# One loop for TensorE's groups 1 to 3 in a three-stage attention and expert kernel, with tiles turned in pairs into two banks

## The chip, the cores and the metric

The kernel runs on one core of a Trainium2 chip. The metric is the device time of one execution in microseconds; the runs are compared by their median. A profiled execution is a separate one, and its trace is what the rows below come from.

## What is computed

The reference has three stages on 4,608 tokens (8 batches of 576) with 512 features:

```python
# 1: decayed linear attention without softmax, 8 heads of 64
scores = scale * (q @ k.T);  ret = scores * Dmat;  x = ret @ v
# 2: soft mixture of experts, 32 slots, 8 experts of 4 slots
logits = x @ phi
d = softmax of logits over the tokens;  slot_input = d.T @ x
slot_out[e] = relu(slot_input[e] @ w1[e]) @ w2[e]
c = softmax of logits over the slots;   x = c @ slot_out
# 3: a gated feed-forward
a = x @ w1;  b = x @ w2;  out = ((a * b) @ w3) @ w_out
```

The change lies in the first stage and in the part of the second that is interleaved with it.

## The kernel before

The tokens are cut into 4 groups (two batches each, `GROUPS`) of 9 tiles of 128 tokens (`TILES`). TensorE (PE in the profile) sets the order of everything. Its program is written out by hand in `group(g)`, and each other engine has a `group(g)` of its own that follows the same order through semaphores. There is no scheduler: what stands in the code is the order on the engine.

For a tile `t` of group `g`, PE does `scores` (L684: products of keys and queries, one tile ahead), `through_state` (L704: the contribution of all earlier tiles), `through_scores` (L718: masked scores by values) and `state` (L733: the running sum of keys by values). VectorE (DVE) masks the scores and scales the result into `x_t`, which lies with features on the partitions. GpSimd (POOL) scales the values. The soft mixture needs x with tokens on the partitions too, so each tile is turned on PE: `turn_x` (L747) makes four 128x128 transposes into one PSUM bank, `X_NAT`, and ScalarE (ACT) copies the bank to `x_nat` (`copy_x`, L1045). A turn therefore waits until the tile before has been copied. After a group come `logits` (L758), `turn_softmax` (L767, L772) and `dispatch` (L782), which PE does while it is in blocks 0, 1 and 3 of the next group.

Where a group's tiles are turned is given by a table, one list for each block `t` of the group; the last entry of a list is turned at the end of the block, the entries ahead of it between `through_state` and `through_scores`. Tile 8 is turned in the next group, behind its first scores:

```python
TURNS = [[], [], [], [0], [1, 2], [3, 4], [5], [6], [7]]
```

The loads of q, k and v go through four slots in SBUF, three of `pkg_sb` and one of `unit_a`. SyncE (SP) issues them in order: for each tile first the keys (L447, behind the wait for the old tile's scores), then the queries (L451, behind the wait for the old tile's output), then keys and values in natural order (L456, behind its state), and behind each tile half a megabyte of weights for later stages (L462, L469). The slot is found by

```python
def place_of(g, t):
    return (g * TILES + t) % SLOTS_IN
```

All four groups are written out on every engine. The third stage is not: there `chunks` makes a hardware loop (`Fori`) of three passes over two chunks each, on every engine, PE included (L1018). Between the two lies the `fold` of w3 and w_out (L827), whose first step waits for ACT (L1094, L1095: `split_hi`) and POOL (L624, L626).

The program of PE, with each float32 product counted as the two passes that it makes (each a weight load and a matmul), has 8,253 instructions: 7,794 up to the loop of the third stage, 238 in that loop, 221 behind it.

Of the kernel before, what the change touches and what calls it, by code (L numbers as in the profile page):

```python
# [34 lines left out]
P = 128  # L35
# [4 lines left out]
GROUPS = BATCH // 2  # L40
# [38 lines left out]
def build(nc, pkg, consts, phi, units, fold_w, out, c_rows):  # L79
    ctx = ExitStack()  # L80
    with ctx:
# [145 lines left out]
        decay_ready = sem("decay_ready")  # L227
        phi_loaded = sem("phi_loaded")
        fold_loaded = sem("fold_loaded")
        q_loaded = [sem(f"q_loaded{i}") for i in range(SLOTS_IN)]  # L230
        k_loaded = [sem(f"k_loaded{i}") for i in range(SLOTS_IN)]
        natural_loaded = [sem(f"natural_loaded{i}") for i in range(SLOTS_IN)]
# [78 lines left out]
        final_copied = sem("final_copied")  # L311
        stored = [sem(f"stored{i}") for i in range(4)]

        def place_of(g, t):
            return (g * TILES + t) % SLOTS_IN

        def loads_of(g, t):
            return ((g * TILES + t) // SLOTS_IN + 1) * 16

        def tile_sb(g, t):  # L320
            n = place_of(g, t)
# [51 lines left out]
        NTILES = GROUPS * TILES  # L373


        TURNS = [[], [], [], [0], [1, 2], [3, 4], [5], [6], [7]]

        def chunks(engine, step):

# [26 lines left out]
        def slot_used(n, at):  # L406

            return (feat_used, n * 4 + (at + 1)) if at < 4 else (final_ready, (n + 1) * CHUNK)

        def is_first(g):  # L410

            return isinstance(g, int) and g == 0

        def nat_used(g, t):

            g0, t0 = divmod(g * TILES + t - SLOTS_IN, TILES)
            if t0 == TILES - 1:
                return out_ready, g0 * TILES + t0 + 1
            return state_ready, g0 * STATES + t0 + 1
# [18 lines left out]
        def _(sp):  # L438
            def load_tile(g, t):
                tile, again = g * TILES + t, not (is_first(g) and t < SLOTS_IN)  # L440
                src = pkg[tile]
                rows = lambda lo, n: src[P * lo:P * (lo + n)].rearrange("(p c) -> p c", p=P)
                if again:

                    sp.wait_ge(scores_ready[0], 2 * (tile - SLOTS_IN + 1))
                    sp.wait_ge(scores_ready[1], 2 * (tile - SLOTS_IN + 1))
                sp.dma_start(tile_sb(g, t)[:, D:2 * D], rows(0, D)).then_inc(k_loaded[place_of(g, t)], 16)  # L447
                if again:

                    sp.wait_ge(out_ready, tile - SLOTS_IN + 1)  # L450
# [60 lines left out]
                sp.dma_start(unit(u), units[u].rearrange("(p c) -> p c", p=P)).then_inc(unit_loaded[places[u]], 16)  # L511

            for u in range(6, UNITS):
                if 6 <= u < 9:

                    sp.wait_ge(state_ready, GROUPS * STATES + (u - 8))
# [148 lines left out]
        def _(pe):  # L665
            mm = nc.tensor.matmul

            def scores(g, t):
# [5 lines left out]
                if not first:  # L674

                    pe.wait_ge(masked, g * (2 * TILES) + 2 * t)
                for a in range(PAIRS):
                    for odd in range(2):
                        rows = slice(HD * odd, HD * (odd + 1))
                        for half in range(2):  # L680

                            later = half == (0 if a >= 2 else 1)
                            lo = HD if later and not first else 0
                            last = mm(psum[HD * half:HD * (half + 1), odd, P * a + lo:P * (a + 1)],  # L684
                                      k_t(g, t)[rows, a, HD * half:HD * (half + 1)], q_t(g, t)[rows, a, lo:P],
                                      start=True, stop=True)
                            if a == PAIRS - 1:
                                last.then_inc(scores_ready[odd], 1)
# [6 lines left out]
            def through_state(g, t):  # L695


                pe.wait_ge(x_t_ready, g * TILES + t)
                pe.wait_ge(state_copied, g * STATES + t)
                n = P // 2 if t == SEAM else P  # L700
                for a in range(PAIRS):
                    for odd in range(2):
# [35 lines left out]
            def turn_x(g, t):  # L738
# [1 line left out]
                if is_first(g) and t == 0:  # L740
                    pe.wait_ge(const_late_loaded, 16)
                pe.wait_ge(x_t_ready, g * TILES + (t + 1))
                if not (is_first(g) and t == 0):

                    pe.wait_ge(x_nat_ready, g * TILES + t)
                for a in range(PAIRS):
                    last = nc.tensor.transpose(psum[:, X_NAT, P * a:P * (a + 1)],  # L747
                                               x_t[:, a, P * t:P * (t + 1)], ident)
                last.then_inc(x_turned, 1)

# [12 lines left out]
            def turn_softmax(g):  # L763

                pe.wait_ge(exp_ready, g + 1)
                for i in range(SUBS):
                    last = nc.tensor.transpose(psum[:, MISC, 96 * i:96 * (i + 1)],  # L767
                                               exp_t[:, P * i:P * (i + 1)], ident96)
# [19 lines left out]
            def group(g):  # L788
                scores(g, 0)
                if not is_first(g):  # L790
                    turn_x(g - 1, TILES - 1)
                    logits(g - 1)
                for t in range(TILES):
                    if t < TILES - 1:
                        scores(g, t + 1)
                    if t > 0:
                        through_state(g, t)
                    for turned in TURNS[t][:-1]:
                        turn_x(g, turned)
# [7 lines left out]
                    for turned in TURNS[t][-1:]:  # L807
                        turn_x(g, turned)

            group(0)  # L810
            pe.wait_ge(phi_loaded, 16)
            for g in range(1, GROUPS):
                group(g)

            def fold_part(n):
# [69 lines left out]
                    if n is not None:  # L885
                        fold_part(n)

            turn_x(GROUPS - 1, TILES - 1)
            logits(GROUPS - 1)

            pe.wait_ge(masked, 2 * NTILES)
# [137 lines left out]
        def _(act):  # L1029
# [10 lines left out]
            def copy_x(g, t):  # L1040
                act.wait_ge(x_turned, g * TILES + (t + 1))
                if t == 0 and not is_first(g):

                    act.wait_ge(sums_ready, g)
                copy(x_nat[:, t, :], psum[:, X_NAT, :]).then_inc(x_nat_ready, 1)  # L1045

            def exp_logits(g):

# [14 lines left out]

            def group(g):
                if not is_first(g):
                    copy_x(g - 1, TILES - 1)
                    exp_logits(g - 1)
                for t in range(TILES):
                    for turned in TURNS[t][:-1]:
                        copy_x(g, turned)  # L1070
                    if t < STATES:
                        copy_state(g, t)
                    for turned in TURNS[t][-1:]:
# [41 lines left out]

            g = GROUPS - 1
            split_hi(0)
            copy_x(g, TILES - 1)
            split_hi(1)
            exp_logits(g)  # L1120
            copy_exp(g)
# [430 lines left out]
```

## Time and profile before

| | us |
|---|---|
| median of 3 runs | 393.46 (391.28 to 394.27) |
| the profiled execution | 392.05 |
| its span from first to last instruction | 390.3 |
| PE busy | 369.6 (95% of the span) |
| POOL, DVE, ACT busy | 165.2, 159.4, 128.2 |
| mean granted TensorE clock | 0.996 of full speed |

The profile counts an engine as busy only while it does work; register, branch, semaphore and DMA-issuing instructions are not counted. In the chain of work that ended last, a piece names the engine, what is written, the line and the number of instructions; "issue" is time in which the engine waited for nothing that the profile shows. In the chain a float32 product counts as several instructions, and some of those that run side by side are left out.

### The profile page before, as it was taken

To read this page: it belongs to the slowest core of one execution; us is meant where nothing else is said; L and a number is where in the kernel's file an instruction comes from. 1 tells how busy PE (TensorE), PEld (TensorE's weight loads), DVE (VectorE), ACT (ScalarE), POOL (GpSimd) and SP (SyncE) were. 2 spreads that over 40 slices of the span, in tenths; PEclk is the share of its full clock that TensorE was granted. 3 is DMA by queue.
4 is the path that set the end of the run, shared out by engine and by line. 5 is a ranking of instruction groups with operands and counts; after the bars stand their busy time and mean duration, and the time that the engine had idled before them with its cause. 6 is when DMAs were issued, how large, how long until landed. Compare 5 with 4: busy or idle time off the path is not lost.

```text
span 390.3 us, 10222 instructions
## 1 busy us (share of the span) xinstructions
PE 369.6 (95%) x4215; PEld 276.1 (71%) x4215; DVE 159.4 (41%) x274; ACT 128.2 (33%) x248; POOL 165.2 (42%) x161
## 2 busy tenths in 40 slices
PE   2999999998999999999999999699899999999996
PEld 2887686876777687555656554478788888888885
DVE  1554475455545464350031002778733332233320
ACT  1022313221323144322252222421733454534442
POOL 1563232223222330753555550776745554545530
PEclk9999999999999999999999999989999999999999
DMA  7996999899899978779899970265406655556322
GB/s 247 395 365 230 398 392 391 310 395 389 312 371 336 393 279 338 280 256 417 348 419 422 419 303 2 41 166 155 131 23 223 225 200 186 189 170 234 117 107 107
DMA packets 37884, 104.25 MB, mean 267 GB/s; under 512 B 3988, under 2 KB 6484, under 8 KB 34004
## 3 DMA queue, kind: packets, MB, share of 16 engines
q1 hardware_dynamic: 37844, 103.66, 71.6%
q8 instruction: 32, 0.52, 0.5%
q14 instruction: 8, 0.07, 0.0%
HBM read 93.32 MB, written 10.32 MB: 266 GB/s over the span
## 4 chain that ended last, share of the span: by engine, by line
PE 90%; DVE 3%; issue 2%; DMA 1%; ACT 1%; POOL 1%; SPq 1%; DVEq 0%; ACTq 0%
PE psum L1018 27%; PE psum L827 12%; PE psum L718 10%; PE psum L684 8%; PE psum L842 7%; PE psum L747 5%; PE psum L983 5%; PE psum L704 4%; PE psum L733 4%; PE psum L782 3%; PE psum L758 2%; DMA pkg_sb<-in_tiles 1%; DVE pair_lo L1393 1%; DVE pair_sum L1379 1%; PE psum L952 1%
## 5 line engine op out<-in xcount | busy, mean ns | idle before, releaser
L650 POOL TENSOR_TENSOR feat<-c_sb 128x512 f32<-128x512 f32 x45 | 56.5, 1266 | 47.5 <-PE psum L1018 46.0
L1219 DVE TENSOR_TENSOR weights_t<-psum,const_sb 128x512 f32<-128x512 f32 x72 | 46.3, 684 | 32.0 <-PE psum L684 32.0
L591 POOL TENSOR_TENSOR pkg_sb<-pkg_sb,const_sb 128x512 f32<-128x512 f32 x27 | 28.2, 1043 | 70.1 <-DMA pkg_sb<-in_tiles 70.1
L1018 PE MATMUL psum<-m_hi,feat_hi 128*128 128x512 f32 x144 | 56.0, 389 | 0.0
L1018 PE MATMUL psum<-m_lo,feat_hi 128*128 128x512 f32 x144 | 56.0, 389 | 0.0
L1018 PE MATMUL psum<-m_hi,feat_lo 128*128 128x512 f32 x144 | 56.0, 389 | 0.0
L428 DVE TENSOR_TENSOR feat_lo<-feat,feat_hi 128x512 fp32r<-128x512 f32 x32 | 24.0, 749 | 63.3 <-ACT feat_hi L1163 62.2
L1163 ACT CAST feat_hi<-feat 128x512 fp32r<-128x512 f32 x45 | 27.6, 622 | 38.6 <-POOL feat L650 38.6
L624 POOL TENSOR_TENSOR w_lo<-fold_raw,w_hi 128x512 fp32r<-128x512 f32 x16 | 20.7, 1296 | 44.4 <-ACT wo_hi L1095 44.4
L1037 ACT COPY state_sb<-psum 128x256 f32<-128x256 f32 x32 | 11.9, 373 | 74.2 <-PE psum L733 74.2
L684 PE MATMUL psum<-pkg_sb 64*64 64x128 f32 (+1 forms) x864 | 28.1, 267 | 7.3 <-DMA pkg_sb<-in_tiles 6.9
L1235 DVE TENSOR_TENSOR x_t<-psum,x_decay 128x512 f32<-128x512 f32 x36 | 24.8, 689 | 22.0 <-PE psum L718 21.8
L718 PE MATMUL psum<-weights_t,pkg_sb 128*64 128x128 f32 x432 | 30.7, 284 | 1.2 <-issue 1.2
L1045 ACT COPY x_nat<-psum 128x512 f32<-128x512 f32 x36 | 21.1, 586 | 32.1 <-PE psum L747 30.0
L684 PEld LDWEIGHTS psum<-pkg_sb 64*64 64x64 f32 x864 | 22.7, 142 | 12.4 <-issue 9.0
L1018 PEld LDWEIGHTS psum<-m_lo,feat_hi 128*128 128x128 f32 x144 | 27.0, 188 | 5.6
L1018 PEld LDWEIGHTS psum<-m_hi,feat_hi 128*128 128x128 f32 x144 | 27.0, 188 | 5.6
L1018 PEld LDWEIGHTS psum<-m_hi,feat_lo 128*128 128x128 f32 x144 | 27.0, 188 | 5.6
L1199 ACT COPY out_sb<-psum 128x512 f32<-128x512 f32 x36 | 21.2, 589 | 21.5 <-PE psum L1018 19.5
L718 PEld LDWEIGHTS psum<-weights_t,pkg_sb 128*64 128x64 f32 x432 | 23.7, 140 | 4.5 <-issue 3.9
L827 PE MATMUL psum<-wo_hi,w_hi 128*128 128x512 f32 x64 | 26.5, 414 | 0.3 <-POOL wo_lo L626 0.3
L827 PE MATMUL psum<-wo_lo,w_hi 128*128 128x512 f32 x64 | 25.0, 391 | 0.0
(138 smaller groups left out, 572.9 us busy)
## 6 DMA issues: line engine op xcount, KB each, us to landing
pkg_sb<-in_tiles SPq DMA_DIRECT2D x59, 256.0 KB, 6.3
pkg_sb<-in_tiles SPq DMA_DIRECT2D x23, 512.0 KB, 7.1
c_sb<-c_rows SPq DMA_DIRECT2D x45, 256.0 KB
unit_a<-in_units SPq DMA_DIRECT2D x11, 1024.0 KB, 11.0
unit_x<-in_units SPq DMA_DIRECT2D x9, 1024.0 KB, 7.8
out<-out_sb SPq DMA_DIRECT2D x36, 256.0 KB, 2.1
fold_raw<-in_fold SPq DMA_DIRECT2D x12, 512.0 KB, 6.8
unit_a<-in_units SPq DMA_DIRECT2D x12, 512.0 KB, 7.8
```

The lines of the kernel that those rows point to most:

```text
L428: engine.tensor_tensor(feat_lo[:, k, :], feat[:, k, :], feat_hi[:, k, :].bitcast(F32), ALU.subtract).then_inc(done, 1)
L591: nc.gpsimd.tensor_tensor(v_nat(g, t).rearrange("p (h d) -> p h d", h=HEADS), v_nat(g, t).rearrange("p (h d) -> p h d", h=HEADS), decay.un ...
L650: nc.gpsimd.tensor_tensor(feat[:, k, :], c_sb[:, s, x, :], c_sb[:, s, y, :], ALU.mult).then_inc(feat_ready, 1)
L684: last = mm(psum[HD * half:HD * (half + 1), odd, P * a + lo:P * (a + 1)], k_t(g, t)[rows, a, HD * half:HD * (half + 1)], q_t(g, t)[rows, a ...
L718: last = mm(out_of(a, odd), v_nat(g, t)[:, HD * h:HD * (h + 1)], weights_t[:, (2 * t + odd) % 4, P * a:P * (a + 1)], start=(t == 0 and a < ...
L827: last = mm(psum[:, f, :], a[:, w % 2, P * f:P * (f + 1)], b[:, w % 2, :], start=(j == 0 and m == 0), stop=(j == FT - 1 and m == 2))
L842: last = mm(psum[SLOTS * e:SLOTS * (e + 1), bank, :], lhs, unit(u)[:, D * e:D * (e + 1)], start=(k == 0 and (r == 0 or u < 16)), stop=(k = ...
L1018: last = mm(psum[:, OUT + b, :], x, y, start=(at == 0 and m == 0), stop=(at == 4 and m == 2))
L1163: copy(feat_hi[:, ORDER[at], :], feat[:, ORDER[at], :]).then_inc(feat_hi_ready, 1)
L1199: copy(out_sb[:, b, :], psum[:, OUT + b, :]).then_inc(final_copied, 1)
L1219: tt(weights_t[:, (2 * t + odd) % 4, :].rearrange("p (k b n) -> p k b n", k=2, b=2), psum[:, odd, :].rearrange("p (k b n) -> p k b n", k=2 ...
L1235: tt(x_t[:, :, P * t:P * (t + 1)].rearrange("p (r b) n -> p r b n", r=2), psum[:, OUT_T:OUT_T + 2, 0:2 * P].rearrange("p r (b n) -> p r b ...
```

## The change

PE's groups 1 to 3 become a hardware loop with the group number in a register; group 0 stays written out, and so do all groups on the other engines. For that, three things change with it.

- A PE instruction in the loop must name the same SBUF address in each pass. The slots of the tiles no longer run on through the groups but are given by a table, the same in each group. A slot is so reused after 3, 4 or 5 tiles where it was always 4: tile 4 follows tile 1 in slot 1, tile 7 follows tile 4 there, and tile 1 of the next group follows tile 7.
- The waits compare with a register. Register instructions work the counts out, and a semaphore instruction carries the wait ahead of `scores` and `through_state` (`tile_begun`, for which nothing waits).
- Tiles are turned two in a row at the end of blocks 4, 5 and 6, into two banks, `X_NAT` and `MISC` in turn, so that the second of a pair need not wait for the copy of the first. Tile 6 is turned in block 7, and tiles 7 and 8 as a pair behind the next group's first scores. A turn now waits for the copy of two tiles before.

The core of the diff:

```diff
+        PLACE = (0, 1, 2, 3, 1, 0, 2, 1, 3)
+
         def place_of(g, t):
-            return (g * TILES + t) % SLOTS_IN
+            return PLACE[t]
...
-        TURNS = [[], [], [], [0], [1, 2], [3, 4], [5], [6], [7]]
+        TURNS = [[], [], [], [], [0, 1], [2, 3], [4, 5], [6], []]
+        TURNED_LATE = (TILES - 2, TILES - 1)
...
+        def turn_bank(t):
+            return psum[:, X_NAT if t % 2 == 0 else MISC, :]
...
                 if not first:
 
                     pe.wait_ge(masked, g * (2 * TILES) + 2 * t)
+                if not isinstance(g, int):
+
+                    pe.sem_inc(tile_begun, 1)
...
                 pe.wait_ge(x_t_ready, g * TILES + (t + 1))
-                if not (is_first(g) and t == 0):
-
-                    pe.wait_ge(x_nat_ready, g * TILES + t)
+                if t >= 2:
+
+                    pe.wait_ge(x_nat_ready, g * TILES + t - 1)
+                elif not is_first(g):
+                    pe.wait_ge(x_nat_ready, g * TILES)
+                    if t == 1:
+                        pe.wait_ge(sums_copied, g)
                 for a in range(PAIRS):
-                    last = nc.tensor.transpose(psum[:, X_NAT, P * a:P * (a + 1)],
+                    last = nc.tensor.transpose(turn_bank(t)[:, P * a:P * (a + 1)],
                                                x_t[:, a, P * t:P * (t + 1)], ident)
...
                 if not is_first(g):
-                    turn_x(g - 1, TILES - 1)
+                    for t in TURNED_LATE:
+                        turn_x(g - 1, t)
                     logits(g - 1)
...
             group(0)
             pe.wait_ge(phi_loaded, 16)
-            for g in range(1, GROUPS):
+            with pe.Fori(1, GROUPS) as g:
                 group(g)
```

Counted as above, PE's program shrinks to 5,134 instructions: 1,469 up to the loop of the groups, 1,620 in it (1,544 weight loads and matmuls, 75 register and semaphore instructions, the branch), and 2,045 behind it.

PE's order before at the end of group 0 (blocks 7 and 8; groups 1 and 2 end alike); the names in brackets are the semaphores that an instruction waits for:

```order
L718 MATMUL psum<-weights_t,unit_a 64x128 [waits v_ready,masked]
L718 MATMUL psum<-weights_t,unit_a 64x128 x7
L733 MATMUL psum<-unit_a 64x64 x8
L747 MATMUL psum<-const_sb,x_t 128x128 [waits x_nat_ready,x_t_ready]
L747 MATMUL psum<-const_sb,x_t 128x128 x3
L704 MATMUL psum<-pkg_sb,state_sb 64x128 [waits state_copied,x_t_ready]
L704 MATMUL psum<-pkg_sb,state_sb 64x128 x7
L718 MATMUL psum<-weights_t,pkg_sb 64x128 [waits v_ready,masked]
L718 MATMUL psum<-weights_t,pkg_sb 64x128 x7
L747 MATMUL psum<-const_sb,x_t 128x128 [waits x_nat_ready,x_t_ready]
L747 MATMUL psum<-const_sb,x_t 128x128 x3
```

The first L747 turns tile 6, the second tile 7. The same place now is the end of the loop's body: block 8 ends without a turn, a register instruction counts the group up, the branch goes back to the loop's start, and behind it stands the pair of late turns for the last group:

```order
L729 MATMUL psum<-unit_a,state_sb 64x128 [waits state_copied]
L729 MATMUL psum<-unit_a,state_sb 64x128 x7
L737 REGISTER_ALU
L738 REGISTER_ALU [waits masked]
L743 MATMUL psum<-weights_t,unit_a 64x128 [waits v_ready]
L743 MATMUL psum<-weights_t,unit_a 64x128 x7
L841 REGISTER_ALU
L841 COMPARE_AND_BRANCH
L776 MATMUL psum<-const_sb,x_t 128x128 [waits x_nat_ready,x_t_ready]
L776 MATMUL psum<-const_sb,x_t 128x128 x3
L776 MATMUL psum<-const_sb,x_t 128x128 [waits x_nat_ready,x_t_ready]
L776 MATMUL psum<-const_sb,x_t 128x128 x3
```

The turn of tile 7 has left block 8 and stands ahead of tile 8's. Block 4 of group 1 had a turn ahead of L718 and one behind L733:

```order
L704 MATMUL psum<-pkg_sb,state_sb 64x64 [waits state_copied,x_t_ready]
L704 MATMUL psum<-pkg_sb,state_sb 64x64 x7
L747 MATMUL psum<-const_sb,x_t 128x128 [waits x_nat_ready,x_t_ready]
L747 MATMUL psum<-const_sb,x_t 128x128 x3
L718 MATMUL psum<-weights_t,pkg_sb 64x128 [waits v_ready,masked]
L718 MATMUL psum<-weights_t,pkg_sb 64x128 x7
L733 MATMUL psum<-pkg_sb 64x64 x8
L747 MATMUL psum<-const_sb,x_t 128x128 [waits x_nat_ready,x_t_ready]
L747 MATMUL psum<-const_sb,x_t 128x128 x3
L684 MATMUL psum<-unit_a 64x128 [waits masked,q_loaded3,k_loaded3]
```

In the loop both stand behind `state`, and the tiles are 0 and 1 instead of 1 and 2:

```order
L721 REGISTER_ALU [waits x_t_ready]
L729 MATMUL psum<-pkg_sb,state_sb 64x64 [waits state_copied]
L729 MATMUL psum<-pkg_sb,state_sb 64x64 x7
L738 REGISTER_ALU [waits masked]
L743 MATMUL psum<-weights_t,pkg_sb 64x128 [waits v_ready]
L743 MATMUL psum<-weights_t,pkg_sb 64x128 x7
L758 MATMUL psum<-pkg_sb 64x64 x8
L776 MATMUL psum<-const_sb,x_t 128x128 [waits x_nat_ready,x_t_ready]
L776 MATMUL psum<-const_sb,x_t 128x128 x3
L776 MATMUL psum<-const_sb,x_t 128x128 [waits sums_copied,x_nat_ready,x_t_ready]
L776 MATMUL psum<-const_sb,x_t 128x128 x3
```

ACT's order before, from the last groups' state copies to the first steps of the fold (L1037 copies the state, L1045 a turned tile, L1094 and L1095 split w3 and w_out):

```order
L1037 COPY state_sb<-psum 128x256 [waits state_ready,out_ready]
L1045 COPY x_nat<-psum 128x512 [waits x_turned] x2
L1094 CAST w_hi<-fold_raw 128x512 [waits x_t_ready,out_ready,fold_loaded]
L1095 CAST wo_hi<-fold_raw 128x512
L1045 COPY x_nat<-psum 128x512 [waits x_turned]
```

Of the two copies ahead of the split the second is tile 7's. Now it stands behind the first split, with that of tile 8:

```order
L1067 COPY state_sb<-psum 128x256 [waits state_ready,out_ready]
L1075 COPY x_nat<-psum 128x512 [waits x_turned]
L1123 CAST w_hi<-fold_raw 128x512 [waits x_t_ready,out_ready,fold_loaded]
L1124 CAST wo_hi<-fold_raw 128x512
L1075 COPY x_nat<-psum 128x512 [waits x_turned] x2
```

So the first split has one copy less ahead of it, the second split one more.

## Rows read from the trace of the kernel before

**Rows 1.** The page: busy time of PE, and the chain by engine.

```profile
PE 369.6 (95%) x4215; PEld 276.1 (71%) x4215; DVE 159.4 (41%) x274; ACT 128.2 (33%) x248; POOL 165.2 (42%) x161
...
PE 90%; DVE 3%; issue 2%; DMA 1%; ACT 1%; POOL 1%; SPq 1%; DVEq 0%; ACTq 0%
```

**Rows 2.** The chain in order of time, first stage: start us, us, what.

```profile
23.83 0.14 issue
...
28.89 1.29 issue
30.19 0.45 PE psum L704 x7
...
88.97 0.82 PE psum L684 x22
...
94.08 1.18 issue
95.26 0.27 PE psum L718
...
107.07 0.82 PE psum L684 x22
...
113.12 0.65 issue
...
126.49 0.40 PE psum L767 x3
...
131.17 0.63 issue
131.80 0.44 PE psum L704 x6
```

**Rows 3.** Busy time between the second and third wait (stretch, length, engines, clock, DMA share, GB/s).

```profile
30.18:94.08 63.90, 63.63 (x1376) 49.99 (x1376) 35.85 (x59) 17.33 (x38) 17.72 (x18) 1.00 0.95 356
```

**Rows 4.** The page: the queue that brings PE's code (packets, MB, share of 16 engines).

```profile
q8 instruction: 32, 0.52, 0.5%
```

**Rows 5.** The chain: the third stage with its loop of three passes.

```profile
280.99 106.09 PE psum L1018 x468
```

**Rows 6.** The chain: turns and the pieces around them, and eight transposes in a row.

```profile
92.58 0.48 PE psum L704 x16
...
100.11 0.28 PE psum L704 x16
100.38 0.59 PE psum L747 x4
...
117.83 0.63 PE psum L747 x4
...
187.88 0.95 PE psum L853 x8
```

**Rows 7.** SP's DMA issues around the loads of tiles 4 and 5 of group 2.

```profile
84.94 0.33 SPq L451 DMA_DIRECT2D pkg_sb<-in_tiles  x1
...
87.90 0.33 SPq L451 DMA_DIRECT2D unit_a<-in_tiles  x1
```

**Rows 8.** L451: the issue at 84.9 alone, then the issue at 68.7 alone.

```profile
DMA to landing us min/median/max: 5.1/5.1/5.1
...
DMA to landing us min/median/max: 2.6/2.6/2.6
```

**Rows 9.** The chain: scores of tile 4 in group 2, and the end of the groups.

```profile
91.76 0.82 PE psum L684 x22
...
153.29 0.60 PE psum L747 x4
...
154.39 0.62 ACT w_hi L1094
...
158.27 3.01 PE psum L827 x12
```

**Rows 10.** The page: DVE's scaling of a tile into x_t.

```profile
L1235 DVE TENSOR_TENSOR x_t<-psum,x_decay 128x512 f32<-128x512 f32 x36 | 24.8, 689 | 22.0 <-PE psum L718 21.8
```

More of the change, by code:

```diff
@@ L229, in build @@
         fold_loaded = sem("fold_loaded")
+        tile_begun = sem("tile_begun")
         q_loaded = [sem(f"q_loaded{i}") for i in range(SLOTS_IN)]
@@ L312, in build, with tile_before @@
         stored = [sem(f"stored{i}") for i in range(4)]
+        PLACE = (0, 1, 2, 3, 1, 0, 2, 1, 3)
         def place_of(g, t):
-            return (g * TILES + t) % SLOTS_IN
+            return PLACE[t]
         def loads_of(g, t):
-            return ((g * TILES + t) // SLOTS_IN + 1) * 16
+            return (g * PLACE.count(PLACE[t]) + (PLACE[:t].count(PLACE[t]) + 1)) * 16
+        def tile_before(g, t):
+            same = [n for n in range(t) if PLACE[n] == PLACE[t]]
+            if same:
+                return g, same[-1]
+            return g - 1, max(n for n in range(TILES) if PLACE[n] == PLACE[t])
         def tile_sb(g, t):
@@ L414, in nat_used @@
         def nat_used(g, t):
-            g0, t0 = divmod(g * TILES + t - SLOTS_IN, TILES)
+            g0, t0 = tile_before(g, t)
             if t0 == TILES - 1:
@@ L443, in load_tile @@
                 if again:
-                    sp.wait_ge(scores_ready[0], 2 * (tile - SLOTS_IN + 1))
-                    sp.wait_ge(scores_ready[1], 2 * (tile - SLOTS_IN + 1))
+                    g0, t0 = tile_before(g, t)
+                    used = g0 * TILES + t0 + 1
+                    sp.wait_ge(scores_ready[0], 2 * used)
+                    sp.wait_ge(scores_ready[1], 2 * used)
                 sp.dma_start(tile_sb(g, t)[:, D:2 * D], rows(0, D)).then_inc(k_loaded[place_of(g, t)], 16)
                 if again:
-                    sp.wait_ge(out_ready, tile - SLOTS_IN + 1)
+                    sp.wait_ge(out_ready, used)
                 sp.dma_start(tile_sb(g, t)[:, 0:D], rows(D, D)).then_inc(q_loaded[place_of(g, t)], 16)
@@ L513, in _ @@
             for u in range(6, UNITS):
-                if 6 <= u < 9:
-                    sp.wait_ge(state_ready, GROUPS * STATES + (u - 8))
+                if u == 6:
+                    sp.wait_ge(state_ready, GROUPS * STATES - 2)
+                if u == 7:
+                    sp.wait_ge(state_ready, GROUPS * STATES)
                 if u == 9:
@@ L699, in through_state @@
                 pe.wait_ge(state_copied, g * STATES + t)
+                if not isinstance(g, int):
+                    pe.sem_inc(tile_begun, 1)
                 n = P // 2 if t == SEAM else P
@@ L765, in turn_softmax @@
                 pe.wait_ge(exp_ready, g + 1)
+                pe.wait_ge(x_nat_ready, g * TILES + TILES - 1)
                 for i in range(SUBS):
@@ L797, in group @@
                         through_state(g, t)
-                    for turned in TURNS[t][:-1]:
-                        turn_x(g, turned)
                     through_scores(g, t)
@@ L806, in group @@
                         dispatch(g - 1)
-                    for turned in TURNS[t][-1:]:
+                    for turned in TURNS[t]:
                         turn_x(g, turned)
@@ L886, in fold @@
                         fold_part(n)
-            turn_x(GROUPS - 1, TILES - 1)
+            for t in TURNED_LATE:
+                turn_x(GROUPS - 1, t)
             logits(GROUPS - 1)
@@ L1044, in copy_x @@
                     act.wait_ge(sums_ready, g)
-                copy(x_nat[:, t, :], psum[:, X_NAT, :]).then_inc(x_nat_ready, 1)
+                copy(x_nat[:, t, :], turn_bank(t)).then_inc(x_nat_ready, 1)
             def exp_logits(g):
@@ L1065, in group @@
                 if not is_first(g):
-                    copy_x(g - 1, TILES - 1)
+                    for t in TURNED_LATE:
+                        copy_x(g - 1, t)
                     exp_logits(g - 1)
                 for t in range(TILES):
-                    for turned in TURNS[t][:-1]:
-                        copy_x(g, turned)
                     if t < STATES:
                         copy_state(g, t)
-                    for turned in TURNS[t][-1:]:
+                    for turned in TURNS[t]:
                         copy_x(g, turned)
@@ L1117, in _ @@
             split_hi(0)
-            copy_x(g, TILES - 1)
+            for t in TURNED_LATE:
+                copy_x(g, t)
             split_hi(1)
```

## The prediction

> **What bounds the kernel now.** I read the busy times and the chain by engine first: PE works 95% of the span and carries 90% of the chain, and 2% of it is "issue", time without a releaser [rows 1]. So a change counts by what it adds to or takes from PE's own sequence. I then read the chain in order of time through the first stage, up to 153.29 [rows 9]. It is a row of PE pieces with few holes: waits without a releaser of 0.14, 1.29, 1.18, 0.65 and 0.63 us [rows 2], 3.89 us in sum.
>
> Where these five stand is the key. Counted in the built program, the first PE instruction behind each is number 706, 962, 3,778, 4,546 and 5,314, always 194 more than a multiple of 256. The stretch between the second and third wait shows it: 1,376 weight loads, 1,376 matmuls [rows 3] and the 64 semaphore instructions of the program are 2,816, or 11 times 256. PE's code comes over a DMA queue of its own in 32 packets, 0.52 MB [rows 4], 16 KB each, 64 bytes for each of 256 instructions. So the waits are for code. The DMA engines are at a share of 0.95 in that stretch [rows 3], and a packet of code stands in line with the loads of the tiles.
>
> How long does code take? The second late piece was entered by PE at 23.97, where the first wait ended, and the next was there at 30.19: 6.22 us [rows 2]. The other three were entered, by counting back 256, inside the pieces that start at 88.97, 107.07 and 126.49, near 89.2, 107.8 and 126.6, and their successors ran at 95.26, 113.77 and 131.80 [rows 2]: 6.0, 6.0 and 5.2 us. I read it as code asked for one piece ahead: a piece runs about 5 us here, so most requests just make it and these did not. They average 5.9 us.
>
> **Turns in pairs.** A single turn costs 0.59 us in the chain, the late one 0.63 [rows 6]. Before, a group has eight of the first kind and one of the second, 5.35 us; the one ahead of L718 in block 4 shortens L704 from 0.48 to 0.28 [rows 6], which makes 5.15. Eight transposes in a row take 0.95 [rows 6]; a pair is just that. Now a group has four pairs and a single turn, 3.80 + 0.59 and 0.04 for the late place: 4.43. That is 0.72 us less in each group, 2.9 us for four, all on PE and so on the path. If a pair cost what two turns do, 1.18, a group would have 5.35 against 5.15, +0.8 in all: this is the upper bound, -2.9 the lower, and I take -2.9, since the row of eight is the same instruction in the same shape. The second bank makes the second turn free of the wait for ACT's copy. ACT's two copies, L1045, then run in a row ahead of the next state copy, with the whole next block of PE to do it in, so they cost nothing; without that room the next `through_state` would wait up to one copy.
>
> **The end of the groups.** Before, ACT copied tile 7 ahead of the first split of w3; PE turned that tile at 153.29, the split began at 154.39 and the fold on PE at 158.27 [rows 9]. Now the split waits only for the last x_t. That is ready some 0.3 us earlier, by 153.29 plus DVE's 0.69 us for a tile [rows 10] and a few hundredths each way. PE has room for both late turns and the logits ahead of the fold. I take -0.3, between -0.6 and 0.
>
> **Register and semaphore instructions.** The body has 75, where a group before has some 36. In the third stage's loop the same kinds are passed without a hole: 468 matmuls in 106.09 us [rows 5]. There an instruction comes every 0.11 us (936 weight loads and matmuls), here every 0.023 (63.90 us over 2,816 [rows 3]), so some may show when PE's queue is short. Lower bound 0; upper bound 39 more in each of three groups at the mean of 0.023, 2.7 us. I take 0.5, near the third-stage row, as most stand where PE has a whole piece of work queued.
>
> **The slots.** Tile 4 now takes the place of tile 1, three tiles back. In group 2 its queries were issued at 84.94, as soon as tile 0's output was there, and landed 5.1 us later, 1.7 us ahead of its scores at 91.76 [rows 7 to 9]. Now they wait for tile 1's output, the point at which tile 5's queries went out at 87.90 [rows 7]. With 5.1 us they would land 1.3 us late; with 2.6, as when SP had been held up and little was in line [rows 8], 1.2 us early. SP will be held up here for a block, with only the keys issued, so I take the second row: 0, and up to 1.3 us in each of three groups, 3.9, for the range. Tile 7 and the next tile 1 have a block with turns, or the logits, for cover. Queued behind tile 4's wait on SP are its values, a weight load and tile 5; these have the dispatch's time more before they are needed. The later wait of unit 7 holds up only weights of the second stage, which PE reads behind the fold's first steps: 0.
>
> **The jump.** This is what decides. The loop starts at instruction 1,469 and ends at 3,088; by the same offset of 194, pieces of code begin at 1,474 and 3,010. So the start lies five instructions before the end of its piece, and the body touches eight pieces, with a ninth asked for ahead. Which are still held when the branch goes back? The third stage answers in part: the program has 32 such boundaries up to its end and 32 packets were fetched [rows 4], so its two jumps (238 instructions over a boundary at 7,874) fetched nothing anew, and no hole is seen [rows 5]. With the piece ahead, that is three pieces held. No row shows eight or nine. I take it that the target, seven pieces back, is gone. Then PE stands with empty hands from the last matmul of block 8 until the code comes, for what a late request costs in PE's time, 5.9 us: in the rows above it had a piece of work to do meanwhile, here it has none. Two jumps: +11.7. The ends are 2.6 us each, the quickest load of queries [rows 8], and, if the five instructions' piece and the one behind it come one after the other, twice 5.9: +5.2 to +23.4. I stay at one wait each, as the groups' ends are as crowded with loads as the places of rows 2.
>
> Here the Trainium skill speaks, in "Runtime: NRT & Kernel Launch", section "Instruction fetch mechanics", with two rules that part. PE has room for 2,048 instructions, it says, refilled in blocks of 256; the body has 1,620, so by that it would seem to fit, and the sum would be that of the first rival below. It also says that only two blocks are held and that a taken branch to any other must fetch before anything runs; that gives the jumps their price. The trace disagrees with the two blocks in the third stage, whose packets [rows 4] show no second fetch.
>
> **The sum.** -2.9 - 0.3 + 0.5 + 0 + 11.7 = +9.0. Code that comes late inside a group stays as it is: the pieces are fetched again in each pass. Against the profiled execution's 392.05 (span 390.3 and 1.75 around it) that gives 401.1. The median of the runs is 393.46, 1.4 above that execution, so I give the time on its footing: 402.5.
>
> **Rivals.** First, that all of the body is held. Then the jumps cost nothing, as in the third stage, and the code of groups 2 and 3 is never late: 1.18 + 0.65 + 0.63 = 2.5 us less [rows 2]. The sum is -2.9 - 0.3 + 0.5 - 2.5 = -5.2, or 388.3. For it speaks that both jumps of the third stage were free and that nothing shows a limit at three; against it that this body is seven times as long. It decides from the number of pieces held: nine, or eight if the piece asked for ahead does not push out the oldest. This is the case that ends faster, chance 0.32.
>
> Second, the target is fetched anew but the pieces between stay. The waits within groups 2 and 3 go (-2.5), and the jump costs between 2.6, if the loads have drained by then, and 5.9: 393.4 to 400.0. For it speaks that the third stage kept its pieces through a jump. Chance 0.17, about half of it within 1% of before.
>
> Third, the two pieces at the loop's start come one after the other, because the second is asked for only when the first is entered. The second wait costs 2.6 to 5.9 more per jump: 407.7 to 414.2. Chance 0.13. The forecast itself has 0.38, which also takes the smaller ways to lose, such as late queries for tile 4; with its own unknowns it reaches from 396.0 (both jumps at 2.6) to some 408 (the upper bounds of the slots or of the turns).
>
> **How the numbers follow.** About 1%, 4 us, is what can be told from no change. Faster by more than that, below 389.5: 0.32, the first rival. Within it, to 397.4: half of the second and a little of the forecast, 0.10. Slower: 0.58. The range runs from 386.5, a little under the first rival, to 409.0, and leaves out the upper part of the third and little else.
>
> **What would show it.** The profile after should have, if I am right, two waits without a releaser or DMA, 4 to 7 us each, between the last L743 of block 8 and the next L706, at the ends of groups 1 and 2. The packets of code tell how much was fetched: the program now has 20 boundaries, so 20 packets mean the first rival, 22 to 24 the second, and some 35, as the eight pieces come again in each of two passes, the forecast. Two waits of 8 us or more say the third. The pairs are right if eight pieces of L776 take 0.95 to 1.0 in the chain; the slots, if no L706 behind the start waits for a DMA; the register instructions, if no other hole has come into the groups. I am wrong if more pieces are held than I believe, or if the offset of 194 moves by five or more, which would put the loop's start into the next piece.

## The result: 4% slower, by one of the two jumps

The changed kernel takes 409.22 us, median of four runs (405.79 to 411.27); the kernel before, in four runs beside it, 393.38 (391.28 to 394.27). The ratio is 1.040, 95% interval 1.035 to 1.044. The prediction was 402.5, with a range from 386.5 to 409.0, so the median lies 0.2 above the range's upper end and 6.7 above the forecast. The profiled execution took 407.85 (span 406.1) against 392.05 (span 390.3): +15.8 us.

The page of the kernel after: busy time of PE, the granted clock in 40 slices of about 10 us, the queue that brings PE's code, and the chain by engine.

```profile
PE 368.1 (91%) x4215; PEld 275.9 (68%) x4215; DVE 159.9 (39%) x274; ACT 126.7 (31%) x248; POOL 167.0 (41%) x161
...
PEclk9999999999995899999999999999999999999999
...
q8 instruction: 29, 0.48, 0.5%
...
PE 84%; issue 6%; DVE 3%; DMA 2%; SPq 1%; ACT 1%; POOL 1%; DVEq 0%; ACTq 0%
```

PE does the same work as before in nearly the same busy time (368.1 against 369.6 us [rows 1]), but "issue", time without a releaser, went from 2% to 6% of the chain. The code's packets fell only from 32 [rows 4] to 29, though the program now has 20 boundaries of a piece of code (256 instructions) where it had 32. And the clock has one dip, in the two slices from about 122 to 142 us.

The chain of the kernel after in order of time (start us, us, what), around the first jump back at 80.78 and the second at 115.97. The last work of a pass is L743 of block 8, the first of the next is L706.

```profile
77.39 0.70 DVE x_t L1265
78.09 0.41 issue
78.50 0.66 PE psum L776 x4
...
79.76 1.02 PE psum L743 x16
80.78 0.82 PE psum L706 x22
81.60 1.07 PE psum L776 x8
82.67 2.71 PE psum L787 x24
...
114.95 1.02 PE psum L743 x16
115.97 6.93 issue
122.90 0.44 PE psum L706
123.35 4.82 issue
128.17 1.55 PE psum L706 x20
129.72 1.96 PE psum L776 x8
131.67 3.90 PE psum L787 x24
```

The two jumps could not be more different. The first costs nothing: L743 ends at 80.78 and L706 begins there. At the second PE stands for 6.93 us, gets through the five instructions up to the boundary in 0.44, and stands for another 4.82. Behind that, the same pieces take longer than behind the first jump: L776 x8 takes 1.96 instead of 1.07, L787 x24 3.90 instead of 2.71.

Busy time around the second jump: the stretch before it, the hole, the 7.40 us behind it, and what follows (stretch, length, the engines PE, PEld, DVE, ACT, POOL with their instructions, granted clock, DMA share, GB/s).

```profile
105.00:115.97 10.97, 10.94 (x240) 9.43 (x235) 5.08 (x8) 3.86 (x8) 3.13 (x3) 1.00 1.01 388
115.97:128.17 12.20, 0.45 (x3) 0.18 (x2) 0.69 (x1) 0.00 (x0) 2.08 (x2) 0.68 0.88 322
128.17:135.57 7.40, 7.40 (x67) 4.10 (x69) 1.29 (x2) 1.17 (x2) 1.04 (x1) 0.60 0.02 8
135.57:145.00 9.43, 9.32 (x266) 8.51 (x267) 7.13 (x12) 2.49 (x7) 0.00 (x0) 1.00 0.44 139
```

PE was busy for 0.45 of 12.20 us, and in the stretch behind, the mean granted clock is 0.60 of full speed, between the two levels of 1.2 and 2.4 GHz; then it is 1.00 again. The DMA engines, fully loaded up to the jump, run dry while PE stands (0.88 over the hole, a share of 0.02 behind it); each load of a tile waits for PE to be done with an older one.

The other holes of the first stage and its end, same view:

```profile
50.53 2.83 issue
...
58.19 1.34 issue
...
71.31 0.77 issue
...
154.38 1.66 issue
...
161.03 1.44 issue
...
175.24 2.98 PE psum L856 x12
```

The fold starts at 175.24, where it started at 158.27 [rows 9]: +16.97 us. The stages behind it, from there to the end of the span, took 230.9 us instead of 232.0. The first stage's difference comes to this:

| term | working | us |
|---|---|---|
| second jump | 6.93 + 4.82 | +11.75 |
| first jump | no hole | 0 |
| slower clock behind it | L706 0.44 + 1.55 - 0.82, L776 1.96 - 1.07, L787 3.90 - 2.71, the second value of each from the first jump or a usual block | +3.25 |
| other waits for code | 9.1 against 3.9 before [rows 2] | +5.2 |
| turns | -0.63 in each of three groups, -0.48 in the last, whose late turns lie behind its end | -2.4 |
| end of the last group | 170.54 to 175.24 is 4.70, against 153.29 to 158.27 [rows 9] | -0.3 |
| first loads in group 0 | PE goes on at 16.43, before at 17.23 | -0.8 |
| sum | against +16.97 | +16.7 |

The 9.1 are the five issue rows of the last fence, 8.04 in all, two short ones, 0.34 and 0.05, and 0.67 ahead of the turn at 78.50. There the chain names DVE's x_t, but that turn takes tile 6, whose x_t had been made a block earlier. What stands just in front of it is the boundary to the body's eighth piece: L743's end at 77.37 and 0.46 for L758 make 77.83, not 78.50. The trace's DMA records fit this: a packet of code began at 76.13 and took 1.09. All of these lie in groups 0, 1 and 3. Group 2, the loop's second pass, has no wait for code up to its jump; before, groups at this place had 1.18 and 0.65 [rows 2].

So of the packets, 20 are the boundaries of the program and nine are extra: the target of the second jump, the piece behind the body's last one, and the seven other pieces of the body. The second pass had no packet of code up to its jump, the third fetched everything. In the stretch of 12.20 us behind the jump the queue view, from 116 to 128 us, has three:

```profile
q8 instruction: 3, 0.05, 2.6%
```

They began at 118.21, 118.40 and 125.77. The packets themselves took 1.54, 2.25 and 1.11 us, so most of the two waits lies before a packet begins and behind its end.

### The profile page after: what moved, and what is told of

It reads as the page before. It is cut to its first block, busy times and chain, and to the rows that moved or that the text cites. A ratio compares the mean times of both kernels' runs of the same rounds, so it can differ in the third digit from the quotient of the medians.

```text
span 406.1 us, 10342 instructions
## 1 busy us (share of the span) xinstructions
PE 368.1 (91%) x4215; PEld 275.9 (68%) x4215; DVE 159.9 (39%) x274; ACT 126.7 (31%) x248; POOL 167.0 (41%) x161
## 4 chain that ended last, share of the span: by engine, by line
PE 84%; issue 6%; DVE 3%; DMA 2%; SPq 1%; ACT 1%; POOL 1%; DVEq 0%; ACTq 0%
PE psum L1048 26%; PE psum L856 11%; PE psum L743 9%; PE psum L706 7%; PE psum L871 7%; PE psum L776 5%; PE psum L1013 4%; PE psum L729 4%; PE psum L758 3%; PE psum L812 3%; PE psum L787 2%; DMA unit_a<-in_tiles 2%; DVE pair_sum L1409 1%; PE psum L982 1%; DVE pair_lo L1423 1%
## 5 line engine op out<-in xcount | busy, mean ns | idle before, releaser
L610 POOL TENSOR_TENSOR pkg_sb<-pkg_sb,const_sb 128x512 f32<-128x512 f32 x28 | 29.2, 1042 | 70.5 <-DMA pkg_sb<-in_tiles 70.5
L706 PE MATMUL psum<-pkg_sb 64*64 64x128 f32 (+1 forms) x896 | 29.9, 267 | 20.3 <-issue 14.0
L706 PEld LDWEIGHTS psum<-pkg_sb 64*64 64x64 f32 x896 | 23.8, 141 | 28.6 <-issue 21.9
L743 PE MATMUL psum<-weights_t,pkg_sb 128*64 128x128 f32 x448 | 31.4, 284 | 0.0
L743 PEld LDWEIGHTS psum<-weights_t,pkg_sb 128*64 128x64 f32 x448 | 24.6, 139 | 4.2 <-issue 3.3
L1075 ACT COPY x_nat<-psum 128x512 f32<-128x512 f32 x36 | 19.7, 589 | 24.5 <-PE psum L776 22.9
L657 POOL TENSOR_TENSOR pair_v<-ab_ext 128x128 f32<-128x128 f32 (+2 forms) x32 | 18.3, 606 | 17.2 <-DVE ab_ext L1429 15.4
```

Source lines behind the costliest of these rows:

```text
L610: nc.gpsimd.tensor_tensor(v_nat(g, t).rearrange("p (h d) -> p h d", h=HEADS), v_nat(g, t).rearrange("p (h d) -> p h d", h=HEADS), decay.un ...
L743: last = mm(out_of(a, odd), v_nat(g, t)[:, HD * h:HD * (h + 1)], weights_t[:, (2 * t + odd) % 4, P * a:P * (a + 1)], start=(t == 0 and a < ...
```

## Experiments

The medians below are each against the kernel before on the same chip: 394.58 us for e1 to e4, 395.23 for e5 to e7 and e10, 395.82 for e8 and e9. Ratios have their 95% intervals. "Filler" means semaphore instructions of PE ahead of group 0, which do nothing but move all code behind them.

### The jumps: the same code written out (e1)

```diff
-            with pe.Fori(1, GROUPS) as g:
+            for g in range(1, GROUPS):
                 group(g)
```

> The changed kernel with the groups written out again on TensorE (new slots and pairs stay). If the loss is the jump, its two waits of 11.8 us and the clock that falls behind them (3.3 us) go: about 392 to 394. If the slots are to blame for the waits for code inside groups 1 and 3 (9.1 us there in the changed kernel, 3.9 before), it stays near 396 to 398. If the loss came from register instructions, the waits inside the groups would go too and the time would be 390 or less.

Measured: 398.13 us, 1.008 [1.005, 1.012]. The loop is therefore about 12 us of the loss (1.040 against 1.008), and without it the rest of the change loses 0.8%. Its profile has 32 packets of code and ten such waits in the first stage, 9.8 us, all at boundaries of pieces, against 3.9 before.

### Turns in pairs alone, and slots alone (e2, e5)

e2 is e1 with the old slots; e5 is the kernel before with the new ones. The edit of e2, against e1:

```diff
-            return PLACE[t]
+            return (g * TILES + t) % SLOTS_IN
...
+            return divmod(g * TILES + t - SLOTS_IN, TILES)
```

The edit of e5, against the kernel before (the counts of loads and the two waits ahead of units 6 and 7 follow the new slots too):

```diff
+        PLACE = (0, 1, 2, 3, 1, 0, 2, 1, 3)
...
-            return (g * TILES + t) % SLOTS_IN
+            return PLACE[t]
...
-                    sp.wait_ge(out_ready, tile - SLOTS_IN + 1)
+                    sp.wait_ge(out_ready, used)
```

> Written out, with the old slots (a tile follows the one four back): the pairs of turns alone. A pair takes 1.02 us in the changed kernel's chain, which makes 0.43 us less in each group, and the fold starts 0.3 earlier: 393.4 - 2.0 = 391.4. If late code eats what the pairs give, because the pieces then run faster than they come: 393.4, no change.

> The kernel before with the new slots alone. The written-out kernel with slots and pairs was 1.0084 of before and with pairs alone 0.9969, so slots alone should be 1.010 to 1.014, 397 to 400, and the extra time should be waits for code at the 256-instruction boundaries, not waits for tiles. Rival: slots and pairs only hurt together (pairs let the second copy delay something): then 393 to 395.

Measured: e2 393.04 us, 0.997 [0.993, 1.001]; e5 398.04 us, 1.009 [1.005, 1.013]. The slots cost some 3.4 us by e5 and 5.1 by e1 less e2. The turns gain 1.2 us by the ratio, which cannot be told from nothing, where pairs and group ends give 2.7 in the table of the first stage (2.4 and 0.3): e2's chain has 7.3 us of waits for code in the first stage, 3.4 more than before.

Waits of PE by line in e5 from 14 to 150 us (us in total, times, longest), then its chain:

```profile
PE psum L718 <- issue: 6.1, 4, 2.3
...
PE psum L698 <- DMA pkg_sb<-in_tiles: 1.0, 1, 1.0
```

```profile
112.64 2.29 issue
...
130.11 8.10 DMA pkg_sb<-in_tiles
```

Mostly it is code that comes late: all waits without a releaser are 8.2 us in this view against 4.1 before. One tile, tile 4 of group 3, came late too. Its 8.10 us in the chain are the time from issue to landing; PE worked through most of them and stood for 1.0. In two places PE also waited for DVE's masked scores, 1.1 us together. Code and tiles come over the same DMA engines, but no run shows how the new slots make code late, and the profile is of a run of 402.55 us, 4.5 above the median; these runs do not settle how the 3.4 us are shared out.

### Where the loop stands among the pieces of code (e4, e3)

The loop starts five instructions ahead of a boundary. Four fillers leave one instruction ahead of it; eight put the start three instructions behind it, so that the body touches seven pieces instead of eight. Nothing else changes. The edit of e3 (in e4 it is `range(4)`):

```diff
+            for _ in range(8):
+                pe.sem_inc(tile_begun, 1)
             group(0)
```

> The changed kernel with eight semaphore instructions at the very start of TensorE's program, where it waits for the first load: the loop's start moves behind the boundary of a piece of code, so that the body touches seven pieces instead of eight. Theory (eight pieces held, and the one asked for ahead pushes out the oldest): no wait at either jump and no late code in groups 2 and 3, 20 or 21 packets of code, about 389 to 392. Rival (a jump back over so much code always has to fetch): as the changed kernel, 406 to 411.

> The same with four instructions, which leave the loop's start one instruction ahead of the boundary. Theory: eight pieces are touched as before, so the waits stay, 405 to 411. If eight extra instructions helped for another reason, four would give half of it.

Measured: e3 391.88 us, 0.994 [0.990, 0.999]; e4 406.04 us, 1.028 [1.019, 1.037].

The kernel with eight fillers (e3): its code's packets, and its chain at the two jumps.

```profile
q8 instruction: 20, 0.33, 0.3%
```

```profile
80.84 1.02 PE psum L743 x16
81.87 0.82 PE psum L706 x22
...
116.03 1.02 PE psum L743 x16
117.06 0.82 PE psum L706 x22
```

20 packets for 20 boundaries, both jumps free, and no wait for code in groups 2 and 3. From four fillers to eight the time falls by 14 us, and from none, by the ratios, by 4.6%, some 18. It is also 6.2 us less than the same code written out (e1): 5.3 of it by e1's 9.8 us of waits for code against 4.5 here, the rest open. One tile came late, tile 4 of group 3, and PE stood 0.80 us for it. The loads were as dense as before; between the jumps, the view of busy time has the clock at 1.00 and the DMA share at 1.00:

```profile
80.84:116.03 35.19, 35.06 (x775) 27.94 (x776) 20.73 (x35) 9.70 (x22) 10.38 (x10) 1.00 1.00 376
```

The kernel with four fillers (e4), chain at its second jump:

```profile
116.84 1.02 PE psum L743 x16
117.86 10.52 issue
128.38 1.55 PE psum L706 x23
```

It has 29 packets again. Its first jump, at 82.68, is free like that of the changed kernel. With one instruction in the target's piece the two waits run into one of 10.52 us, near the 11.75 of two with five instructions between. The DMA records show the order: in e4's hole two packets of code began, at 120.15 and 125.78, the second 4.67 us after the first had ended. The second piece is thus not on its way beside the first; it comes after it, and PE's work in the target's piece only splits the hole in two.

### One jump instead of two (e6)

```diff
-            with pe.Fori(1, GROUPS) as g:
+            with pe.Fori(1, GROUPS - 1) as g:
                 group(g)
+            group(GROUPS - 1)
```

> The changed kernel with groups 1 and 2 in the loop and group 3 written out: one jump instead of two. If only the second jump of the changed kernel costs (as its trace has it: the first shows no wait), the 15 us go and group 2 has no late code: 393 to 396. If each single jump costs half of it, 400 to 403.

Measured: twelve runs in two kinds. Eight lie between 392.45 and 398.25 us, and the ratio, 1.003 [0.998, 1.007], leaves the others out (the median of all is 396.58); three lie between 416.74 and 418.56, and one at 441.38, with a mean granted clock of 0.841 where the three have 0.967 to 0.975, which I cannot explain. The profile fell on one of the long ones (418.21). Its chain at the only jump and behind:

```profile
83.88 1.02 PE psum L743 x16
84.90 6.72 issue
91.63 0.44 PE psum L706
92.07 4.83 issue
96.90 1.55 PE psum L706 x20
98.45 1.91 PE psum L776 x8
...
113.08 8.54 DMA pkg_sb<-in_tiles
```

and its packets:

```profile
q8 instruction: 35, 0.57, 0.6%
```

26 boundaries and nine extra. So a first jump can cost as much as a second: 11.55 us in two waits and 2.0 by the slower clock in L706 and L776, 13.6 in all. The 8.54 us in the chain are again a load from issue to landing, under which PE worked; it stood 0.76 us for that tile. The two kinds lie some 22 us apart, and the jump is only part of that. In this execution the clock also fell behind four other waits for code of about 2 us (2.57, 2.12, 2.18 and 1.99), to a granted clock of 0.58 to 0.65 over 4 to 5 us, and the same work took about 1.6 us more each time, 6.3 together. None of the shorter runs was profiled, so what makes up the rest of the difference, and that their jump was free, is not shown. The time makes it likely: with 13.6 us in it, the rest of a run of some 395.6 us would have to be faster than any run here.

The times at which the packets of code began show what decides whether a jump costs. The last piece of the body is its eighth; the one behind it, the ninth, is outside the loop.

| profile, jump at | wait for the eighth piece | next packets of code behind the eighth's | the jump |
|---|---|---|---|
| changed kernel, 80.78 | 0.67 | none before 118.21 | free |
| changed kernel, 115.97 | none, held | 118.21 and 118.40 | 6.93 + 4.82 |
| e4, 82.68 | 0.64 | none before 116.29 | free |
| e4, 117.86 | none, held | 116.29, then 120.15 | 10.52 |
| e6, 84.90 | none | 87.04 and 87.65 | 6.72 + 4.83 |

Where the jump was free, no ninth piece was fetched in that pass; where it cost, two packets came close to the jump, and the counts (29 for 20 boundaries) make them the ninth piece and the target. So the ninth comes in the place of the oldest, the target. What lets it be asked for is less clear. It is not the length of the stay in the eighth piece: PE began there 2.28 us before the first jump of the changed kernel and 2.31 before the second. In these profiles it was asked for where PE went into the eighth without a wait, and not where PE had waited for it. That rule is read from five jumps; no run sets it.

### How many pieces are held (e8, e9)

More fillers, to move the loop far from a boundary: with 170 the body still touches seven pieces, with 200 it ends 23 instructions into an eighth. The edit of e8 (in e9 it is `range(200)`):

```diff
+            for _ in range(170):
+                pe.sem_inc(tile_begun, 1)
             group(0)
```

> The changed kernel with 170 semaphore instructions at the start of TensorE's program: the loop's body starts 165 instructions into a piece of code and still touches seven pieces. Theory of eight pieces held: no waits at the jumps and 21 packets of code or so; the time is that of the shift by eight, 391.9, plus up to 4 us of the 170 instructions that the first load does not cover. Rival (what counts is that the loop starts at the beginning of a piece): 11 us more.

> The same with 200: the body ends 23 instructions into an eighth piece. Theory: at the second jump the target is gone and 6 us or so are waited for it, then the pieces come one by one again, 29 packets: 398 to 404. As the target piece now holds 61 instructions of the loop, the second wait is shorter than the changed kernel's 4.8. Rival (the piece behind is not asked for in so short a stay): as the shift by 170.

Measured: e8 410.74 us, 1.038 [1.028, 1.048]; e9 416.68, 1.053 [1.046, 1.060]. Both times mislead, since the fillers themselves cost far more than the 4 us I had allowed. The chain's start in e8, then in e9:

```profile
4.23 22.68 issue
26.91 1.99 PE psum L706 x30
```

```profile
4.40 27.25 issue
31.65 1.99 PE psum L706 x30
```

PE starts its first matmul only at 26.91 and 31.65; 30 more fillers take 4.74 us more, 0.16 each. What the two were made for is in the packets and at the jumps: e8 has 20 packets, and e9:

```profile
q8 instruction: 21, 0.34, 0.3%
```

```profile
142.63 0.82 PE psum L706 x22
```

21 packets for its 21 boundaries, and both jumps free: at the first L706 begins at 107.13, 0.01 behind the last L743; at the second at 142.63, where that ends. My expectation for e9, extra packets as in the changed kernel, was wrong: a body on eight pieces is held whole. Its last stay is short, 23 instructions against 79 in the changed kernel, and the ninth piece was never fetched while the loop ran: no packet of code began between 103.85 and 181.36. That the short stay is the reason is my reading.

### Other slots (e7, e10)

Since the slots cost, I tried an order in which tile 4 takes the place of tile 0 and the reuse after three tiles falls to tiles 2, 5 and 8 instead of 1, 4 and 7, in the kernel with eight fillers (e7) and in the one written out (e10).

```diff
-        PLACE = (0, 1, 2, 3, 1, 0, 2, 1, 3)
+        PLACE = (0, 1, 2, 3, 0, 2, 1, 3, 2)
...
+                if u == 8:
+                    sp.wait_ge(out_ready, NTILES)
```

> The loop shifted by eight instructions, with the slot that serves three tiles of a group given to tiles 2, 5 and 8 instead of 1, 4 and 7, so that dispatch, pairs of turns or the logits lie between a tile and the reuse. If the reuse after three tiles without such cover bunches the loads and makes code late, the waits for code in groups 0 and 1 (about 4 us) shrink: 388 to 390. If the three-tile distance itself is the cause, as e3_shift8: 391.9.

> The same slots with the groups written out. By the first reading of the expectation before, 393 to 395, between the written-out kernel with the changed slots (1.0084 of before) and that with the old ones (0.9969); by the second, 1.008 again.

Measured: e7 393.43 us, 0.993 [0.988, 0.998]; e10 397.19, 1.005 [1.001, 1.009]. Neither can be told from its twin with the change's slots (0.994 and 1.008). Both loops that sit right beat the kernel before by 0.6 to 0.7%, and their intervals overlap, so neither of the two can be called the better.

## Why the prediction was right in kind and short in size

**What decides.** The prediction put the whole sign on the jump and on where the boundaries of code lie (194 more than a multiple of 256). For the cost of the jump that held: e1 and e3 take it away, the one by having no jump and the other by moving it eight instructions. It also named this last as what would make it wrong. But the sign does not hang on the jump alone. Without it the sum is -2.7 us, and e1, which is the change without it, was 0.8% slower than before, some +3.3, with 5.9 us more of waits for code.

**The jump, the step that failed in part.** It said: the target is gone at both jumps, one wait of 5.9 us each, +11.7. The sum for the jumps is +11.75, but by chance. The first jump is free, as in the first rival, and the second has two waits one behind the other, 6.93 and 4.82, as in the third. The single waits were near the 5.9 read from [rows 2]. The sentence "I take it that the target, seven pieces back, is gone" does not hold in general: e9's eight pieces stayed through both jumps, and e3's and e8's seven. What drives the target out is the piece asked for ahead, the ninth: it was fetched at the jumps that cost and not at those that were free (the table under e6). The prediction had this possibility as a condition in its first rival, "eight if the piece asked for ahead does not push out the oldest", but gave it to both jumps alike.

That a lost target costs two waits and not one was the third rival's point, with 0.13 for both jumps. e4 bears it out: with one instruction in the piece there is still all of 10.52 us to wait, and the second packet begins after the first has ended. The forecast's 35 packets, 15 more than the boundaries, were 29, since only one of two passes was fetched again.

The Trainium skill, in "Runtime: NRT & Kernel Launch", section "Instruction fetch mechanics", gives PE room for 2,048 instructions in blocks of 256, which is eight pieces, and says beside it that only two blocks are held. The runs agree with the first: eight are held in e9, and eight and one asked for ahead are not. They disagree with the second: e3 jumps back over six boundaries and fetches nothing.

**The clock, a term that was missing.** After standing 12.20 us PE's granted clock was 0.60 for 7.40 us, and the same work took 3.25 us more. The prediction had no term for what a long hole does to the work behind it.

**Code that comes late inside a group.** It was left "as it is", at 3.9 us, and measured 9.1 in the changed kernel, 7.3 and 9.8 in e2 and e1. Which boundary is late moves with every edit, and the 3.9 of one profile were no constant. Together with the clock this is 8.4 us; the first loads (-0.8) and the stages behind (-1.1) gave some back, and the 6.5 that are left are nearly the 6.7 us by which the forecast was short.

**The turns.** Two rows of the chain of the kernel after, in block 4 of group 1:

```profile
63.44 0.28 PE psum L729 x16
...
65.21 1.03 PE psum L776 x8
```

Predicted -0.72 in each group, measured -0.63 (5.35 before, now 3 x 1.02 + 1.07 + 0.59 = 4.72): a pair costs 1.02 and not the 0.95 of [rows 6]. The 0.20 taken off for the shorter L704 in block 4 was wrong, since that piece takes 0.28 in the changed kernel too (other blocks have 0.48); the seam's tile uses half the columns there whether or not a turn stands ahead. The two errors nearly cancel: -2.4 against -2.9 in the first stage.

**Ends of groups and register instructions.** The fold follows the last L743 by 4.70 instead of 4.98 us, the -0.3 that was forecast. The semaphore and register instructions show nowhere in the chain; the lower bound, 0, held.

**The slots.** Taken at 0 with an upper bound of 3.9. e5 measures +3.4, near the upper end. In the changed kernel no L706 behind the start waits for a DMA (the one such wait, 1.4 us at 16.43, is for the first fill of the fourth slot in group 0), so the 0 for tile 4's own wait held there. It was found where the prediction looked for it in two other profiles, before tile 4 of group 3: 1.0 us in e5 and 0.8 in e3, under the bound of 1.3. The larger part of what e5's profile shows is late code, which the prediction did not tie to the slots at all.

**The measurement.** Medians of the kernel before moved from 393.4 to 395.8 between chips; each ratio is against its own.

## What to carry to other kernels

A loop on TensorE whose body fills eight pieces of 256 instructions can be free or cost 12 us a jump, and the same body laid over seven pieces was free in all three profiles (e3, e7, e8), so where it starts within a piece decides; count the boundaries in the built program, compare with the packets of the code's queue, and move the start behind a boundary with a handful of instructions. When the time beside a jump is costed, add what the slower clock does to the work behind the hole, and count two waits, not one, if the start lies just ahead of a boundary. An edit that should gain 2 or 3 us on an engine can lose it again in code that comes late (e2): read the chain for holes at boundaries before believing the gain. And read a DMA piece of the chain beside the engine's own rows: 8.54 us from issue to landing were 0.76 us of waiting (e6).

## What the runs showed of the hardware

- Three passes over seven pieces (e3, e8) or eight (e9) were fetched once: 20, 20 and 21 packets of 16 KB.
- With a ninth piece fetched around the jump, the whole body came again, nine packets more (29 for 20 boundaries, 35 for 26), and PE stood for 6.93 and 4.82 us, 6.72 and 4.83, or 10.52 at once.
- Where the next piece had to come as well, its packet began only after the target's had ended (e4: 120.15 with 0.96 us, then 125.78).
- The same program took 392 to 398 us in eight runs and 417 to 419 in three (e6); in the one profiled, of the longer kind, the jump was 13.6 of it.
- After 12.20 us with hardly any work the granted clock was 0.60 over 7.40 us.
- 170 semaphore instructions ahead of PE's first matmul put it at 26.91 us instead of some 4, and 30 more by another 4.74 us. Eight cost nothing that could be seen.
